# Reordering the first steps of a chunked attention scan, and one weight load before the handover

**Profiler page.** How to read it: one execution, slowest core, us unless ns; L and a number is a source line. 1 busy time by engine, 2 the same in 40 slices (tenths; PEclk the granted TensorE clock), 3 DMA queues, 4 the chain that set the end, 5 groups by cost and what they waited for, 6 DMA issues and landing times.

```text
span 949.4 us, 26325 instructions
## 1 busy us (share of the span) xinstructions
PE 858.8 (90%) x11113; PEld 819.5 (86%) x11113; DVE 598.3 (63%) x1182; ACT 424.9 (45%) x816; POOL 181.9 (19%) x196
## 2 busy tenths in 40 slices
PE   1759998989987997989899899999999999999998
PEld 1659888878887986988789799999999999999998
DVE  8995867866776586380467655757377574775622
ACT  2564347336437428426265344632456324652311
POOL 6260462272182083132000000000000000000000
PEclk9878997996997999998989999999999999999999
DMA  9651573572573482353890010000100020000000
GB/s 328 200 182 47 170 235 101 182 253 84 182 266 117 152 277 97 86 149 102 293 407 3 1 50 22 1 1 17 56 21 1 1 63 9 21 1 2 21 21 21
DMA packets 58677, 100.79 MB, mean 106 GB/s; under 512 B 28529, under 2 KB 40562, under 8 KB 54898
## 3 DMA queue, kind: packets, MB, share of 16 engines
q1 hardware_dynamic: 58562, 99.11, 31.5%
HBM read 76.40 MB, written 22.70 MB: 104 GB/s over the span
## 4 chain that ended last, share of the span: by engine, by line
PE 40%; DVE 8%; ACT 1%; issue 1%; DVEq 0%; ACTq 0%
PE psum L1372 19%; PE psum L1432 9%; PE psum L1398 8%; PE psum L1452 2%; DVE stats L1241 1%; PE psum L1468 1%; DVE res L1251 1%; DVE hid L1187 1%; DVE res L1232 1%; DVE tok L1243 1%; DVE xn L1176 1%; DVE cv L1264 1%; DVE res L1233 1%; DVE cv L1262 1%; DVE gs L1182 0%
## 5 line engine op out<-in xcount | busy, mean ns | idle before, releaser
L1372 PE MATMUL psum<-xn,w 128*128 128x384 f32 x640 | 125.1, 339 | 0.2 <-DVE xn L1176 0.2
L1372 PEld LDWEIGHTS psum<-xn,w 128*128 128x128 f32 x640 | 110.5, 188 | 1.1 <-issue 0.6
L1372 PE MATMUL psum<-xs,w 128*128 128x384 f32 x512 | 97.4, 343 | 6.1 <-PEq L1583 3.9
L1372 PEld LDWEIGHTS psum<-xs,w 128*128 128x128 f32 x512 | 91.7, 194 | 6.5 <-issue 6.5
L1398 PE MATMUL psum<-w,gs 128*128 128x320 f32 x576 | 89.9, 310 | 4.2 <-DVE gs L1182 4.1
L1398 PEld LDWEIGHTS psum<-w,gs 128*128 128x128 f32 x576 | 86.3, 188 | 5.7 <-DVE gs L1182 5.7
L714 PE MATMUL bank<-at,kb 64*64 64x64 f32 x1536 | 53.1, 241 | 35.6 <-DVE kb L498 20.8
L714 PEld LDWEIGHTS bank<-at,kb 64*64 64x64 f32 x1536 | 48.3, 151 | 39.3 <-issue 31.8
L751 PE MATMUL bank<-inv_t,rhs 128*80 128x128 f32 x384 | 61.0, 331 | 11.8 <-ACT inv_t L654 5.7
L444 POOL TENSOR_TENSOR xi<-xi,w_end 40x320 f32<-40x320 f32 x44 | 31.0, 722 | 206.9 <-issue 151.6
L529 DVE TENSOR_TENSOR inv<-inv,outer 128x31 f32<-128x31 f32 (+15 forms) x186 | 65.0, 349 | 6.4
(11 more groups left out here) (128 smaller groups left out, 1671.1 us busy)
## 6 DMA issues: line engine op xcount, KB each, us to landing
kb<-in_kb SPq DMA_DIRECT2D x24, 512.0 KB, 8.1
rt<-in_rt SPq DMA_DIRECT2D x12, 1024.0 KB, 7.2
w_in<-in_tables SPq DMA_DIRECT2D x13, 499.0 KB, 3.7
high_scratch<-w_in SPq DMA_DIRECT2D x13, 499.0 KB, 3.7
low_scratch<-w_in SPq DMA_DIRECT2D x13, 499.0 KB, 3.8
at<-in_a SPq DMA_DIRECT2D x6, 1024.0 KB, 5.0
zt<-in_vt SPq DMA_DIRECT2D x12, 512.0 KB, 8.8
w_in<-in_w SPq DMA_DIRECT2D x18, 260.0 KB, 4.0
```

The costliest lines, as they stand in the source:

```text
L1372: last = mm(ps[bank][:, 0:HALF], a[:, 128 * f:128 * f + 128], y[:, HALF * half:HALF * (half + 1)], start=(i == 0), stop=(i == len(every) - 1))
```

**Timings so far.**

- time, median of 3 runs: 943.82 us (943.68 to 951.17)
- profiled execution: its own time / its span: 951.17 us / 949.4 us
- busy: PE, PEld, DVE, ACT, POOL: 858.8, 819.5, 598.3, 424.9, 181.9 us
- 20 to 40 us: PE, DVE, ACT, POOL busy: 13.65, 19.41, 10.27, 3.25 us
- 40 to 115 us: PE, DVE, ACT, POOL busy: 63.84, 60.23, 38.85, 27.73 us
- 600 to 940 us: PE, DVE, ACT, POOL busy: 336.21, 198.04, 138.72, 6.05 us
- granted TensorE clock, 40 to 115 / 600 to 940 us: 0.84 / 1.00 of full speed

**Task.**

```python
# r, k, v, w, a, b: (4, 8, 768, 40) float32; w is a decay in 0.85..0.95
for t in range(S):                       # part 1, per batch and head
    y[:, :, t] = einsum('bhd,bhde->bhe', r_t, state)
    Sa = einsum('bhde,bhe->bhd', state, a_t)
    state = state * w_t[:, :, None, :] - einsum('bhd,bhe->bhde', Sa, b_t) + einsum('bhd,bhe->bhde', v_t, k_t)
x = y.transpose(0, 2, 1, 3).reshape(4, 768, 320)
h = relu(x @ w_in)                       # part 2, w_in 320 x 1024
x = (h * sigmoid(conv3(h))) @ w_out      # 1024 x 320
u = x + real(fft(fft(x, axis=1), axis=2))  # part 3
out = u + relu(layernorm(u) @ w_ch1) @ w_ch2   # 320 x 1280, 1280 x 320
```

**Modification.** Four edits. The multiplication of `at` by the decays in the first step, of which VectorE had chunk 0 and GpSimd chunk 1, is wholly VectorE's. The clearing of `inv_t` and `x_t` on GpSimd is moved from before the job list to behind the fourth `keys` job of the first step. In `START`, the fourth `decays` job of the first step is moved from before `ends` to behind the first `sub` job. And the load of `w2` is issued behind that of `w1`, ahead of the second half of the rows (`late`), instead of behind them.

```diff
 START = """
 scan:1:0:0 scan:1:0:1 scan:1:0:2 scan:1:0:3 weights:2:0:0 decays:1:0:3 decays:1:0:1 keys:1:0:0 at:1:0:0 decays:1:0:0
-keys:1:0:2 decays:1:0:2 ends:1:0:0 gram:1:1:0 ...
-scan:2:0:1 gram:1:1:3 eye:1:0:0 scan:2:0:3 split:1:0:0 fetch:0 sub:1 sub:1 sub:1 ta:1:0:3 ...
+keys:1:0:2 ends:1:0:0 gram:1:1:0 ...
+gram:1:1:3 eye:1:0:0 scan:2:0:3 split:1:0:0 fetch:0 sub:1 decays:1:0:2 sub:1 sub:1 ta:1:0:3 ...
@@ block.sync
             if stage == "tables":
...
                 sp.dma_start(w1[:, 0, 2, :].bitcast(F32), dram["last"][:, 0:FF]).then_inc(s_w1, 16)
+                for k, part in enumerate(("high", "low")):
+                    sp.dma_start(w2[:, k, :, :]..., dram[part][:, W1:W1 + W2]).then_inc(s_w2, 16)
             if stage == "late":
                 load_rows(1)
-
-                for k, part in enumerate(("high", "low")):
-                    sp.dma_start(w2[:, k, :, :]..., dram[part][:, W1:W1 + W2]).then_inc(s_w2, 16)
@@ block.gpsimd
-        nc.gpsimd.memset(inv_t[:, :, :, :], 0.0).then_inc(s_zero, 1)
-        nc.gpsimd.memset(x_t[:, :, :], 0.0).then_inc(s_zero, 1)
         for job in whole:
             stage, g, c, b = job
-            if stage == "at":
+            if stage == "at" and g:
                 pool.wait_ge(s_a, 16 * (g + 1))
                 pool.wait_ge(s_decay, NB * (g + 1))
-                for cc in range(2) if g else (1,):
+                for cc in range(2):
...
+            if stage == "keys":
+                if g == 0 and b == NB - 1:
+                    nc.gpsimd.memset(inv_t[:, :, :, :], 0.0).then_inc(s_zero, 1)
+                    nc.gpsimd.memset(x_t[:, :, :], 0.0).then_inc(s_zero, 1)
@@ block.vector
             elif stage == "at" and g == 0:
                 dve.wait_ge(s_a, 16)
                 dve.wait_ge(s_decay, NB)
-                nc.vector.tensor_tensor(at_chunks[:, :, 0, :], at_chunks[:, :, 0, :], decay_pcs[:, :, 0, 0:C],
-                                        ALU.mult).then_inc(s_at, 1)
+                for cc in range(2):
+                    x = at_chunks[:, :, cc, :]
+                    by = decay_pcs[:, :, cc, 0:C]
+                    nc.vector.tensor_tensor(x, x, by, ALU.mult).then_inc(s_at, 1)
```

More of the change, by code:

```diff
@@ L45 @@
 scan:1:0:0 scan:1:0:1 scan:1:0:2 scan:1:0:3 weights:2:0:0 decays:1:0:3 decays:1:0:1 keys:1:0:0 at:1:0:0 decays:1:0:0
[L46 to L55, removed]
+keys:1:0:2 ends:1:0:0 gram:1:1:0 gram:1:1:1 keys:1:0:3 keys:1:0:1 gram:1:1:2 scan:2:0:0 scan:2:0:2 scan:2:0:1
+gram:1:1:3 eye:1:0:0 scan:2:0:3 split:1:0:0 fetch:0 sub:1 decays:1:0:2 sub:1 sub:1 ta:1:0:3 at:2:0:0 ta:1:0:1
+gram:1:0:2 gram:1:0:3 sub:1 halve:0 gram:1:0:1 ta:1:0:2 ta:1:0:0 sub:1 sub:1 sub:1 gram:1:0:0 tb:1:0:3 tb:1:0:1 sub:1
+tb:1:1:3 sub:1 tb:1:1:0 akv:1:0:1 tb:1:0:0 sub:1 tb:1:0:2 akv:1:0:0 keys:2:0:2 put:0 sub:1 sub:1 sub:1 sub:1
+keys:2:0:0 ends:2:0:0 sub:1 sub:1 fetch:1 keys:2:0:3 sub:1 decays:2:0:2 sub:1 sub:1 decays:2:0:3 tb:1:1:1 sub:1
+akv:1:0:2 sub:1 tb:1:1:2 akv:1:0:3 sub:1 keys:2:0:1 sub:1 put:1 sub:1 sub:1 gram:2:1:2 gram:2:1:1 sub:1 decays:2:0:1
+sub:1 sub:1 decays:2:0:0 gram:2:1:3 sub:1 sub:1 sub:1 gram:2:1:0 unsplit:1:0:0 split:2:0:0 halve:1 eye:2:0:0 mj:1:0:1
+mj:1:0:0 sub:2 diag:1:0:0 sub:2 mt:1:0:0 mt:1:0:1 sub:2 sub:2 pu:1:0:2 pu:1:1:2 sub:2 pu:1:1:0 sub:2 pu:1:0:3 pu:1:1:1
+pu:1:0:0 sub:2 sub:2 sub:2 gram:2:0:2 gram:2:0:1 pu:1:0:1 pu:1:1:3 weights:3:0:0 sub:2 sub:2 sub:2 sub:2 gram:2:0:3
+sub:2 gram:2:0:0 sub:2 sub:2
 """
@@ L391, in _ @@
                 sp.dma_start(w1[:, 0, 2, :].bitcast(F32), dram["last"][:, 0:FF]).then_inc(s_w1, 16)
+                for k, part in enumerate(("high", "low")):
+                    sp.dma_start(w2[:, k, :, :].rearrange("p f d -> p (f d)").bitcast(F32), dram[part][:, W1:W1 + W2]).then_inc(s_w2, 16)
             if stage == "late":
                 load_rows(1)
-                for k, part in enumerate(("high", "low")):
-                    sp.dma_start(w2[:, k, :, :].rearrange("p f d -> p (f d)").bitcast(F32), dram[part][:, W1:W1 + W2]).then_inc(s_w2, 16)
         sp.wait_ge(s_conv, 16)
```

**Predicted.** Attention was taken to end at about 470 us, with VectorE leading at its start, and feed-forward to fill PE. From 943.8 us, the start's 0.7 and the handover's 0 gave 943.1 us, range 938.5 to 947.0.

**After the run.** New time over old: 1.0053, so slower.

| | before | after |
|---|---|---|
| time, median of 20 runs each | 943.5 us (938.5 to 951.2) | 950.3 us (944.7 to 953.0) |
| ratio after / before | | 1.0053, 95% interval 1.0033 to 1.0075 |
| profiled execution: its own time / its span | 951.17 / 949.4 us | 944.68 / 942.9 us |
| last matmul of the first block ends | 469.6 us | 460.8 us |
| from there to the end of the span | 479.8 us | 482.1 us |

A forecast was written before the change was run, and what follows sets the result against it.

The forecast's parts named there:

- I take these two as cancelling: 0.: Handover: up to 1.4 us won on SyncE's last stores against `y` store and rows about 6 us later; net 0.
- up to 1.4 us won on SyncE's last six stores: Handover: the six stores, 4.43 us to issue, go faster if the queue is clear of `w2`; up to 1.4 us.
- the estimated 6: Handover: store of `y` and rows behind 2.6 MB more, about 6 us at the queue's 400 GB/s.
- The named way to the other side: Handover: rows wait for all of `w2`, block starts about 2.5 us later, 945.6 us; no chance of its own given.
- The start: First block's start: `split` gains only about 0.7 us, a shift expected to mostly reach the end of attention.
- VectorE's scaling was to end at 21.6 us: Start: VectorE's scaling of `at` and `kb` ends near 21.6 us instead of 23.8, 2.2 us earlier.
- would catch the fourth scan of the second step: Start: fourth scan waits for the `decays` copy behind `inv<-eye`; copy ends near 31.0 us, scan near 33.7.
- TensorE's first grams start 0.8 us earlier: Start: PE's first grams, which ScalarE follows, start some 0.8 us earlier, so the `decays` copy ends near 31.0 us.
- the forecast had 6.3: Start: VectorE's products of `at` and `kb` take 5.3 us alone, estimated 6.3 us with some overlap with GpSimd.

**Why the prediction was wrong.**

The main cause of the measured loss is the `w2` load: 2.6 MB put ahead of the batch-0 store of `y` and of the rows that the second block needs. With that load moved alone the kernel took 1.0044 times the time before (1.0016 to 1.0073), with the changed start alone 1.0010 (0.9985 to 1.0035), and with everything 1.0053 (1.0033 to 1.0075). With only half of the load (1.3 MB) moved ahead the ratio was 1.0001 (0.9970 to 1.0033).

The forecast was 943.1 us, no change to speak of, within 938.5 to 947.0. Measured were 950.3 us against 943.5 for the kernel before.

- **The step that failed: "I take these two as cancelling: 0."** The prediction had seen both sides of the handover: up to 1.4 us won on SyncE's last six stores, against rows that come later behind 2.6 MB more. The gain was real where it said: the six stores took 2.83 us to issue instead of 4.43 (2.8 to 3.4 us in the three profiled kernels with the whole load early, 3.4 to 4.4 in the four with it late). But it was worth nothing, because those stores were no longer what ended the block. The loss was real too: the time from the store to the read of the rows went from 2.26 to 9.04 us, 6.8 us more (5.6 and 5.8 in the two other kernels with the whole load early), near the estimated 6. It runs through ScalarE's cast (6.22 us of waiting) and VectorE's subtraction (3.13 us), which then ended last. Two effects on parallel chains don't cancel; the later chain ends the block. Worked out that way from the rows before (VectorE's subtraction ended at 471.4 us, SyncE's stores at 472.8), a delay of 3.1 us makes the block about 1.7 us later; TensorE's idle time before the new block was 1.8 us longer on the average of the profiles.
- **The named way to the other side was right in its mechanism**: the rows wait for all of `w2`, ScalarE's and VectorE's last operations move behind them, and the block starts about 2.5 us later. In the profiles it started 1.8 us later, and 3.0 us were lost by the end. The other 1.2 us is time of the first 32 matmuls of the block, which ran more at 1.2 GHz (granted clock 0.68 over them in the changed kernel, 0.77 before, 1.00 with the changed start alone). That second term wasn't in the prediction; that it comes from the longer idle time is likely, not shown.
- **The start: `split`, VectorE's first step of the inversion, was to come 0.7 us earlier; it came 0.6 later.** VectorE's scaling was to end at 21.6 us and ended at 22.3. That a `decays` copy put behind ScalarE's copy `inv<-eye` would catch the fourth scan of the second step was right: the scan waited 2.03 us, and with the copy left in its old place `split` started at 32.93 us instead of 34.95. Wrong was that TensorE's first grams start 0.8 us earlier. They need both halves of `at` and two `kb` tiles, which VectorE now does alone in a row, and they began at 21.22 us instead of 20.76; ScalarE's chain behind them, and so the copy, moved 0.4 us later. VectorE's operations also met GpSimd's run of `kb` products: the first `kb` product took 1.59 us instead of 0.67, a scan 1.79 instead of 1.24. So the first of VectorE's products began 0.4 us later, and the whole row of them took 6.6 us where the forecast had 6.3. The Trainium skill, in "Trainium Architecture — The Big Picture", section "What this means for kernel authors", says that on the engines' side of SBUF only VectorE and GpSimd contend, for a shared port that one of them locks. The rows agree: the slow `kb` product ended at 17.21 us, about 0.6 us after GpSimd went from its third product to its fourth (16.6), so it took about its usual 0.67 us from there. In the time, the whole start is too small to be seen (0.9 us, -1.4 to +3.3).
- **Left open.** The handover explains 3.0 us in the profiles, where the `w2` load alone measured 4.2 (1.5 to 6.9) and the whole 5.0 (3.1 to 7.1). A further 0.4 us lies just before: from VectorE's batch-0 product, behind which `y` is stored, to the last matmul it was 11.7 us in the changed kernel and with `w2` alone moved, and 11.3 in the kernel before. The remaining 1 to 2 us may be noise or lie in the attention part, whose length changed by up to 14 us between profiles with the clock. The mean granted clock of each single run narrows this down. A straight line through time against clock (58 runs of the kernel before, 29 of the changed one, 12 of each other) gives about 0.6 us for each 0.001 of clock; at equal clock the changed kernel is 4.0 us slower (3.1 to 5.0), the one with the `w2` load alone 3.1 (1.8 to 4.4), the one with the changed start alone 0.5 (-0.8 to +1.8). This is an estimate, since an edit can itself change the clock. By it the load keeps most of the loss and the start has little, and about 1.5 us go with a lower clock (0.956 on the mean in the changed kernel, 0.9585 before).

**What to carry to other kernels.**

A load that is moved earlier isn't free because nothing waits for it: count the bytes it puts ahead of the next small transfer that something does wait for, and follow that one's chain to the join. Here 1.3 MB fitted into the slack and 2.6 MB didn't (ratios 1.0001 and 1.0044), and issuing the 2.6 MB from another engine changed nothing (1.0050). At a join, take the later of the chains, never the sum of a gain on one and a loss on another; and where profiled executions differ by more than the effect, compare stretches between fixed events, not spans.

**What the runs showed of the hardware.**

- **Another engine's queue gave no protection.** With all of `w2` issued by ScalarE, the 80 KB stores of SyncE's queue still needed 7.90 us to the rows' issue (2.26 without it, 8.03 with `w2` in SyncE's own queue). The Trainium skill says in "DMA: Bandwidth & Descriptors", section "Issuing engines are not separate DMA queues", that transfers of all issuing engines run on the same 16 engines and interleave. The sharing agrees: the last part of the 2.6 MB load of `w1`, in SyncE's queue, landed 15.3 us after its issue, against 8.8 in the kernel before. Because that `w1` stood ahead of the store in every run, none shows whether the interleaving would let a small store past a load in another queue.
- **An idle TensorE may cost twice.** The three kernels with 4.8 to 5.4 us of idle time at the handover needed 7.2 to 8.5 us for the 32 matmuls behind it, the five with 2.8 to 3.9 us needed 5.8 to 7.4; the granted clock over them was 0.68 in the changed kernel and 1.00 in the one with the changed start alone. The two ranges overlap, so this is a tendency of eight profiles, not a rule.
- **GpSimd's memset did not slow VectorE, its products did.** Beside the last 1.3 us of the 3.51 us memset of `inv_t` and the 0.63 us memset of `x_t` behind it, three `kb` products of VectorE took 1.88 us together; in the kernel before, beside products of GpSimd, three took 4.85.
